# A recurrent attention stage ahead of two feed-forward stages: bonus sums in column parts, GpSimd's weight subtraction moved by two tiles

### What does this kernel compute?

```python
def _attn_ref(r, k, v, w, u) -> np.ndarray:
    B, H, S, D = r.shape
    state = np.zeros((B, H, D, D), dtype=np.float32)
    y = np.zeros_like(r)
    for t in range(S):
        kt, vt, rt = (k[:, :, t], v[:, :, t], r[:, :, t])
        cur = np.einsum('bhd,bhe->bhde', u[None] * kt, vt)
        y[:, :, t] = np.einsum('bhd,bhde->bhe', rt, state + cur)
        state = w[None, :, :, None] * state + np.einsum('bhd,bhe->bhde', kt, vt)
    return y.astype(np.float32)
# r, k, v: (4, 8, 768, 48); w, u: (8, 48)
...
# h = x @ w_in; g = h - tanh(h); x = g @ w_out; then each token's best of 8 experts
```

### What was edited?

GpSimd's subtraction for w_in piece b - 2 of a chunk stands behind the `rk` product of tile b - 2 of the next chunk, and the last two behind the last chunk. The bonus is made with u as the stationary side, padded to 32 columns: four products write four column parts of TensorE, rows 32q of one bank, one tile earlier than before. ScalarE copies that result (`bonusT`), TensorE turns it with one transpose one tile later, and ScalarE takes the two columns in use of each part. The buffers for `kst` are four and no longer two. The idle products at the start are 13 and no longer 8. (Waits and orders of the new steps are in the diff.)

```diff
--- before.py
+++ after.py
@@ -166,11 +166,12 @@
 
         ksrs = sb("ksrs", [P, B, 2, PAIRS, P])
         ks, rs = (ksrs[:, :, i, :, :] for i in range(2))
-        kst = sb("kst", [P, 2, DM])
+        kst = sb("kst", [P, B, DM])
         am = sb("am", [P, 2, 2, 4 * P])
         rk = sb("rk", [P, 2, PAIRS, P])
-        u_sb = sb("u_sb", [P, PAIRS, 2])
-        bonus = sb("bonus", [P, 2, H])
+        u_sb = sb("u_sb", [P, PAIRS, EP])
+        bonusT = sb("bonusT", [P, P])
+        bonus = sb("bonus", [P, 2, PAIRS, 2])
 
         bv = sb("bv", [P, 2, PAIRS, P])
 
@@ -187,7 +188,8 @@
         scores = [[banks[0], banks[1]], [banks[2], banks[3]]]
         y = psum("y", [P, 2, 512])
         upd = psum("upd", [P, 512])
-        bonus_ps = bank7[:, 0:H]
+        turned_ps = bank7[:, 0:P]
+        bonus_ps = bank7[:, P:2 * P]
 
         decay_clear = sem("decay_clear")
         decay_in = sem("decay_in")
@@ -220,6 +222,8 @@
         masked = sem("masked")
         rk_made = sem("rk_made")
         bonus_done = sem("bonus_done")
+        bonus_kept = sem("bonus_kept")
+        bonus_turned = sem("bonus_turned")
         bonus_taken = sem("bonus_taken")
         bv_made = sem("bv_made")
         summed = sem("summed")
@@ -329,13 +333,17 @@
                         pool.tensor_tensor(rk[0:ROWS, b % 2, :, :], krT_sb[0:ROWS, b, 0, :, :], krT_sb[0:ROWS, b, 1, :, :],
                                            ALU.mult).then_inc(rk_made, 1)
 
-                        if b >= 2:
-                            wait_apart(pool, passed_low, (high_made, 2 * c + b - 1))
-                            pool.tensor_tensor(piece_of(c, b - 2, win_l_flat), raw[:, b - 2, :],
-                                               piece_of(c, b - 2, win_h_flat).bitcast(F32),
-                                               ALU.subtract).then_inc(low_made, 1)
+                        if b < 2 and not is_first(c):
+                            low(c - 1, b)
+
+                def low(c, i):
+                    wait_apart(pool, passed_low, (high_made, 2 * c + i + 1))
+                    pool.tensor_tensor(piece_of(c, i, win_l_flat), raw[:, i, :], piece_of(c, i, win_h_flat).bitcast(F32),
+                                       ALU.subtract).then_inc(low_made, 1)
 
                 chunks(pool, chunk)
+                low(CH - 1, 0)
+                low(CH - 1, 1)
 
                 imp = dict(allow_small_or_imprecise_dtypes=True)
                 pool.memset(consts["ones"][:, :], 1.0).then_inc(consts_made, 1)
@@ -374,6 +382,11 @@
                                    y[0:ROWS, :, 0:2 * P].rearrange("p i (j t) -> p i j t", j=2),
                                    ACT.Copy).then_inc(y_taken, 1)
 
+                def keep_bonus(n):
+                    act.wait_ge(bonus_done, n + 1)
+                    wait(act, bonus_turned, n)
+                    act.activation(bonusT[:, :], bonus_ps, ACT.Copy).then_inc(bonus_kept, 1)
+
                 def store(c, b):
                     act.wait_ge(y_taken, B * c + b + 1)
                     for s in range(2):
@@ -384,9 +397,10 @@
                     for b in range(B):
                         n = B * c + b
 
-                        act.wait_ge(bonus_done, n + 1)
+                        act.wait_ge(bonus_turned, n + 1)
                         wait(act, bv_made, n - 1)
-                        act.activation(bonus[:, b % 2, :], bonus_ps, ACT.Copy).then_inc(bonus_taken, 1)
+                        act.activation(bonus[:, b % 2, :, :], turned_ps.rearrange("p (q r) -> p q r", q=PAIRS)[:, :, 0:2],
+                                       ACT.Copy).then_inc(bonus_taken, 1)
 
                         act.wait_ge(loaded[b], 16 * (c + 1))
                         act.wait_ge(bonus_taken, n + 1)
@@ -398,7 +412,7 @@
                                 half = row_of(q, r)
                                 last_bv = act.activation(bv[:, b % 2, q, half * HI:half * HI + D],
                                                          v_sb[:, b, head_at(q, r)], ACT.Copy,
-                                                         scale=bonus[:, b % 2, 2 * q + r:2 * q + r + 1])
+                                                         scale=bonus[:, b % 2, q, r:r + 1])
                         last_bv.then_inc(bv_made, 1)
                         if b > 1:
                             store(c, b - 2)
@@ -408,10 +422,14 @@
                             take(c, b - 1)
                         elif not isinstance(c, int) or last:
                             take(c - 1, B - 1)
+                        if not last or b + 2 < B:
+                            keep_bonus(n + 2)
                         if b >= 2:
                             wait_apart(act, passed_act, (raw_loaded[b - 2], 16 * (c + 1)))
                             act.activation(piece_of(c, b - 2, win_h_flat), raw[:, b - 2, :], ACT.Copy).then_inc(high_made, 1)
 
+                keep_bonus(0)
+                keep_bonus(1)
                 chunks(act, chunk)
                 act.wait_ge(wl_done, 1)
                 act.activation(wlT[:, :], upd[:, :], ACT.Copy).then_inc(wl_taken, 1)
@@ -451,8 +469,8 @@
                 def scale_t(c, b):
 
                     dve.wait_ge(loaded[b], 16 * (c + 1))
-                    wait(dve, updated, B * c + b - 1)
-                    dve.tensor_tensor(kst[:, b % 2, :], k_sb[:, b, :], pkt[:, :], ALU.mult).then_inc(scaled_t, 1)
+                    wait(dve, updated, B * c + b - B + 1)
+                    dve.tensor_tensor(kst[:, b, :], k_sb[:, b, :], pkt[:, :], ALU.mult).then_inc(scaled_t, 1)
 
                 dve.memset(decay[:, 0, :], 1.0).then_inc(decay_clear, 1)
                 dve.memset(y[32:HI, :, 0:2 * P], 0.0)
@@ -505,6 +523,8 @@
                             dve.wait_ge(scored, 2 * n + s + 1)
                             dve.tensor_tensor(am[:, b % 2, s, :], scores[b % 2][s][:, :], mask[:, :],
                                               ALU.mult).then_inc(masked, 1)
+                        if is_first(c) and b == 0:
+                            scale_t(0, 1)
                         if b + 2 < B:
                             scale(c, b + 2)
                             if not last:
@@ -537,14 +557,13 @@
 
                 scale_t(0, 0)
                 scale(0, 1)
-                scale_t(0, 1)
                 chunks(dve, chunk)
 
             @block.tensor
             def _(pe):
 
                 pe.wait_ge(masks_made, 3)
-                keep_warm(pe, banks[0], ident, 8)
+                keep_warm(pe, banks[0], ident, 13)
                 pe.wait_ge(pkpr_made, 1)
                 for q in range(PAIRS):
                     t = pe.transpose(bank7[:, q * P:(q + 1) * P], pkpr[:, q, 0:P], ident[:, :])
@@ -569,11 +588,17 @@
                         pe.wait_ge(u_in, 16)
                         pe.wait_ge(pkt_made, 1)
                     pe.wait_ge(rk_made, n + 1)
+                    wait(pe, bonus_kept, n)
+                    for q in range(PAIRS):
+                        last = pe.matmul(bank7[q * EP:(q + 1) * EP, P:2 * P], u_sb[0:ROWS, q, :], rk[0:ROWS, b % 2, q, :],
+                                         start=True, stop=True, skip_group_check=True)
+                    last.then_inc(bonus_done, 1)
+
+                def turn_bonus(c, b):
+                    n = B * c + b
+                    pe.wait_ge(bonus_kept, n + 1)
                     wait(pe, bonus_taken, n)
-                    for q in range(PAIRS):
-                        last = pe.matmul(bank7[:, 2 * q:2 * q + 2], rk[0:ROWS, b % 2, q, :], u_sb[0:ROWS, q, :],
-                                         start=True, stop=True)
-                    last.then_inc(bonus_done, 1)
+                    pe.transpose(turned_ps, bonusT[:, :], ident[:, :]).then_inc(bonus_turned, 1)
 
                 def turn_emb():
                     pe.wait_ge(emb_scaled, 1)
@@ -613,7 +638,7 @@
                             wait_apart(pe, passed_pe, (scaled_t, n + 1), (state_added, n - B))
                         for q in range(PAIRS):
                             for r in range(2):
-                                last = pe.matmul(upd[r * HI:r * HI + D, q * D:(q + 1) * D], kst[:, b % 2, head_at(q, r)],
+                                last = pe.matmul(upd[r * HI:r * HI + D, q * D:(q + 1) * D], kst[:, b, head_at(q, r)],
                                                  v_sb[:, b, head_at(q, r)], start=(q == 0), stop=True,
                                                  skip_group_check=True)
                         last.then_inc(updated, 1)
@@ -651,16 +676,22 @@
                     for b in range(B):
                         if b + 1 < B:
                             score(c, b + 1)
-                            bonus_of(c, b + 1)
+                            turn_bonus(c, b + 1)
                         elif not last:
                             score(c + 1, 0)
-                            bonus_of(c + 1, 0)
+                            turn_bonus(c + 1, 0)
```

(10 more changed lines are left out.)

### What did one profiled run look like?

The page is one execution under the profiler, slowest core; times in us unless marked ns, Lnnn a source line. Parts: engine busy times, 40 slices in busy tenths (PEclk is TensorE's granted clock), DMA queues, the critical chain, the costliest instruction groups (busy, mean ns, idle before and its releaser), DMA issues. The chain is left out here.

```text
span 939.6 us, 18988 instructions
## 1 busy us (share of the span) xinstructions
PE 886.1 (94%) x5550; PEld 788.1 (84%) x5551; DVE 552.1 (59%) x888; ACT 480.1 (51%) x1048; POOL 270.3 (29%) x319
## 2 busy tenths in 40 slices
PE   7778787899999999999999999999999999999995
PEld 7667676678889989989989989888898989999995
DVE  6445544279999999999999999742112121212110
ACT  3334433466677777777777686603323333333331
POOL 3321323212233334344333433221322222232311
PEclk6687977899999999999999999969999999999998
DMA  7465644631158688687787779729868827811100
GB/s 210 116 180 146 177 121 136 231 108 44 49 173 285 214 270 277 222 269 268 213 300 238 232 258 318 235 65 350 319 245 302 289 90 276 300 47 34 42 10 1
DMA packets 97880, 179.94 MB, mean 192 GB/s; under 512 B 9739, under 2 KB 24109, under 8 KB 97456
## 3 DMA queue, kind: packets, MB, share of 16 engines
q1 hardware_dynamic: 83888, 163.89, 53.1%
q0 software_dynamic: 3968, 10.82, 3.4%
q10 hardware_dynamic: 9984, 4.72, 2.0%
HBM read 114.90 MB, written 65.86 MB: 192 GB/s over the span
## 5 line engine op out<-in xcount | busy, mean ns | idle before, releaser
L1076 POOL TENSOR_TENSOR ew_l<-ew_raw,ew_h 128x512 fp32r<-128x512 f32 x96 | 126.7, 1327 | 215.1 <-DVE poly L1278 210.8
L993 PE MATMUL y_ps<-wout_h,g_h 128*128 128x392 f32 x384 | 132.1, 344 | 4.0 <-ACT x_sb L1186 3.6
L994 PE MATMUL y_ps<-wout_l,g_h 128*128 128x392 f32 x384 | 130.6, 340 | 0.0
L995 PE MATMUL y_ps<-wout_h,g_l 128*128 128x392 f32 x384 | 130.5, 340 | 0.0
L993 PE MATMUL h_ps<-xT_h,win 128*128 (+1 forms) x288 | 113.0, 393 | 1.6 <-DVE diff L1259 1.6
L1431 DVE TENSOR_TENSOR ex_hT_l<-e_bank,ex_hT_h 128x512 fp32r<-128x512 f32 x62 | 40.0, 686 | 125.3 <-ACT ex_hT_h L1587 125.3
L994 PE MATMUL h_ps<-xT_l,win 128*128 (+1 forms) x288 | 112.6, 391 | 0.0
L995 PE MATMUL h_ps<-xT_h,win 128*128 (+1 forms) x288 | 112.4, 390 | 0.0
L1166 ACT ACTIVATE g_h<-poly 128x512 fp32r<-128x512 f32 x96 | 61.1, 636 | 86.6 <-DVE poly L1278 86.1
L1587 ACT ACTIVATE ex_hT_h<-e_bank 128x512 fp32r<-128x512 f32 x62 | 33.8, 597 | 120.2 <-PE e_bank L1501 116.1
L1466 POOL DMA_INDIRECT out_dram<-ex_o_sb,put_i x31 | 31.1, 1002 | 205.7 <-ACT ex_o_sb L1571 205.7
(11 more groups left out here) (183 smaller groups left out, 1893.9 us busy)
## 6 DMA issues: line engine op xcount, KB each, us to landing
ew_raw<-in_w SPq DMA_DIRECT2D x96, 256.0 KB, 3.2
w_h<-ew_h SPq DMA_DIRECT2D x96, 256.0 KB, 3.4
w_l<-ew_l SPq DMA_DIRECT2D x96, 256.0 KB, 2.7
w_ex<-w_h SPq DMA_DIRECT2D x14, 1536.0 KB, 11.6
w_ex<-w_l SPq DMA_DIRECT2D x14, 1536.0 KB, 15.2
kv_sb<-in_kv SPq DMA_DIRECT2D x24, 384.0 KB, 3.6
krT_sb<-in_krT SPq DMA_DIRECT2D x40, 192.0 KB, 4.0
x_dram<-xt_sb ACTq DMA_DIRECT2D x48, 96.0 KB, 2.1
```

The source lines that it names most:

```text
L993: pe.matmul(out, lh, rh, start=start, stop=False)
L994: pe.matmul(out, lh, rl, start=False, stop=False)
L995: return pe.matmul(out, ll, rh, start=False, stop=stop)
L1076: pool.tensor_tensor(ew_l[:, slot, :], raw, ew_h[:, slot, :].bitcast(F32), ALU.subtract).then_inc(ew_l_made, 1)
```

### What were the times without the change?

| | |
|---|---|
| median of 3 runs | 936.85 us (935.96 to 939.76) |
| the profiled execution | 941.57 us, span 939.6 us |
| granted TensorE clock, mean | 0.944 |
| TensorE busy | 94% of the span |
| VectorE, ScalarE, GpSimd busy | 59%, 51%, 29% |

### What was expected?

Where the change acts, TensorE's own order, with a stop twice a chunk, was taken to set the time. Gains of 32 + 24 + 12 less 20 give 48 us off the time before: 890 us predicted, range 876 to 916.

### What happened to the run time?

The edit saved 6.4% of the run time.

| | before | after |
|---|---|---|
| median | 937.07 us | 877.87 us (874.31 to 879.98, 4 runs) |
| ratio | | 0.936, 95% interval 0.932 to 0.940 |
| span of the profiled execution | 939.6 us | 877.6 us |
| mean granted clock | 0.944 | 0.983 |

The changed kernel is 59 us faster. In a second set of runs it took 880.03 us beside 938.94 us (0.9371, 0.9334 to 0.9408). The two profiles lie 62 us apart, since the profiled execution of the kernel before (941.57 us) was slower than its median.

The account below looks back on a forecast made before the run.

Parts of the forecast that it names:

- Twelve stops of 2.7 us that go with the subtraction moved: Attention, twice a chunk: TensorE's waits for rk behind GpSimd's subtraction nearly vanish, about 32 us less.
- The clock that stays up: TensorE's products behind each stop in the attention: no fall to about half speed, about 2 us less each, 24 us.
- The bonus in four narrow products and a transpose: TensorE's bonus step in each attention tile: some 0.5 us in place of about 1.0, 12 us less over 24 tiles.
- The give-back of 20 us: Attention: 20 us taken off the gains for ScalarE's extra copy, faster loads and a few remaining short clock drops.
- ScalarE's added copy: One copy more per attention tile, beside eight bv of 321 ns, brings ScalarE close to a tile's period; within the 20 us.
- the faster loads: Attention loads, 231 GB/s at the 4.75 us tile pace, must run faster still; within the 20 us.
- short drops of the clock: A few short falls of TensorE's granted clock that remain in the attention; within the 20 us.
- The fear that the added round trip: TensorE to ScalarE and back moves the stop to the later tile, the clock falls as before: about 942 us; slower 0.03.

### Why was the prediction right, and where its sum was off?

The main cause of the 59 us is GpSimd's order. In the kernel before, a subtraction that waited for ScalarE stood ahead of the rk product that TensorE asked for next, and TensorE stopped eleven times, twice in each chunk but the last, for 29.4 us in all, with a half clock behind each stop. With the subtraction alone moved by two tiles the kernel took 880.6 us in place of 936.4 us, and a tile 4.74 us in place of 7.41 us. With everything changed, but the subtraction moved by one tile only, ten such stops were back, and the kernel took 923.5 us.

The prediction said 890 us (876 to 916); measured were 877.9 us. Its sum is 48 us, which from 936.85 us gives 889 us. Point by point:

- Twelve stops of 2.7 us that go with the subtraction moved, 32 us: the mechanism held. The count was one too high, since behind the subtraction of the last tile no rk product follows, and the price a little too low, 3.0 us a stop; that the two cancel is luck. With the stops filled by idle products the kernel took 909.2 us, with the stops taken away 880.6 us: 29 us between them, and 32 us between the ends of the two attentions.
- The clock that stays up, about 2 us behind each stop, 24 us: 27 us. Ten idle products in each stop, with nothing else changed and the rk product as late as ever, brought 936.4 us down to 909.2 us. The products of am behind a stop took 1.08 us in place of 1.95 us. A stop cost 2.4 us this way; about 2 of the 27 us lie ahead of the first stop, in a start at half speed that lasted longer in the profile of the kernel before. The Trainium skill (TensorE: Matmul & The Clock Gate, Part 1) describes the low clock as the default that activity releases; the trace agrees, with a granted clock of 1.00 in the 4 us up to the end of a stop, 0.62 in the 4 us behind it, and 0.95 and then 1.00 with TensorE busy throughout. From 84 to 124 us, with the stops filled, it was 1.00 in every stretch.
- The bonus in four narrow products and a transpose, 0.5 us a tile in place of 1.0, 12 us: at full clock a tile fell from 4.74 to 4.38 us, 0.36 us, or 9 us over 24 tiles (products and transpose take 0.61 us, not 0.5). Alone, with the stops still there, it brought 12 us (924.4 us), some of its products running at half clock. On top of the moved subtraction no gain is shown: 880.6 us became 877.9 us, and 880.0 us in the second set, with overlapping intervals, and the attention ended 2 us later than with the subtraction alone moved.
- The give-back of 20 us, for ScalarE's added copy, the faster loads and short drops of the clock, was the term that was mis-sized most. The three gains as measured alone, 29 + 27 + 12, make 68 us; the change brought 59 us, so 9 us were given back, and this is nearly the whole distance to 890 us. By the ends of the attentions it is 32 + 27.5 + 12.7 less 57.7, some 15 us, and then the larger clock term has a share in the distance. About 3 us of it are no loss at all: the 12 us of the bonus hold savings at half clock that are gone once the clock is up. ScalarE, which was named first, was not what stopped TensorE: TensorE waited 0.4 us for its copy, once, while ScalarE waited itself, 19.8 us from 40 to 130 us, for the parts that it copies in 277 ns each.
- The rest of what was given back had another source than the one named. The loads did run faster, 274 GB/s in a steady stretch in place of 231, but they are also wanted earlier: the bonus made two tiles ahead asks for each rk a tile sooner, and GpSimd stood 26.2 us for loads of krT; four times TensorE stood for it, 7.0 us in all, with the half clock behind it (0.50 from 16 to 20 us, 0.74 from 64 to 68 us). Making the bonus one tile ahead again took these stops away and the time to 872.3 us; loading krT ahead of kv did nearly the same, 873.0 us. The shorter attention also meets the load of w_outT at its end, 2.8 us of waiting.
- The fear that the added round trip from TensorE over ScalarE and back would only move the stop to a later tile (942 us) did not come true. Where stops did come back, with the subtraction one tile later, they were waits for an rk behind the subtraction; for ScalarE's copy TensorE waited 0.4 us there too.
- The four buffers for kst and the 13 idle products were given no term, and rightly: with two buffers the kernel took 873.8 us, with eight idle products 876.3 us, neither slower.

Open: whether the two kst buffers are faster by themselves or by the order of the first tile, which that run undid together with them; why the times of the kernel with the subtraction alone moved fall in two pairs 9 us apart, the slower pair at a lower mean clock; and how much of the best versions' time is bound by the amount of loads whatever their order.

### What carries over to other kernels?

In the stream of an engine off the critical path, side work that waits for a third engine should be placed behind everything that the critical engine will ask for next; count how many tiles ahead that is, since asking for it a tile earlier moves the safe place by a tile too. A stop of TensorE is to be priced with the half clock behind it: here 2.4 us on top of 3.0 us, and it can be tested in one run by idle products in the gap. Work made further ahead needs its loads further ahead: look at the queue order before taking a longer lead.

### What was not expected of the hardware?

VectorE and GpSimd slow each other when both read from SBUF. The timeline of the kernel after shows it in the middle of the attention (start us, us):

```profile
60.99 0.36 DVE L555 TENSOR_TENSOR state<-state_sum,decay 112x192 f32<-112x192 f32 x1
...
66.46 1.27 POOL L341 TENSOR_TENSOR win<-raw,win 128x512 f32 x1 [1.65 <-ACT win L429]
...
66.81 1.13 DVE L555 TENSOR_TENSOR state<-state_sum,decay 112x192 f32<-112x192 f32 x1 [0.63 <-PE y L655]
```

The same product of VectorE took 0.36 us alone and 1.13 us when GpSimd's subtraction ran beside it; it ended at 67.94 us, 0.2 us behind the end of the subtraction at 67.73 us. The same holds for the others of this line from 47 to 109 us: each that starts behind the start of a GpSimd instruction ends about 0.2 us behind that instruction's end. One that started first, at 43.28 us with GpSimd's rk at 43.47 us, took 0.36 us. In the groups its mean is 1118 ns after and was 358 ns before, where GpSimd stood still in its wait each time. GpSimd is slowed as well: its rk product went from 1264 to 1570 ns in the mean. The Trainium skill (SBUF — State Buffer, Who interferes with whom) states that a VectorE instruction with two SBUF inputs contends with a GpSimd instruction that reads SBUF; the trace agrees. Here it cost no time in the steady part, since TensorE was not waiting for the state, but VectorE's load of 3.97 us in 4 is partly this waiting.

A second one, though the expectation of that run had it: 2.5 us of idle products, eleven times, made a kernel 27 us faster, though the rk product that TensorE waits for came no earlier in its tile.
